# Double buffers for the packed values, a later sum of squares, and a refinement moved to VectorE

## What was changed

pk and pkg get a second buffer, used by even and odd batches in turn, each with its own semaphore for the store; a write now waits for the store two batches back. The sum across partitions of the first half (total) moves in step 5 from behind the first score matmuls to behind s1, the scores of the batch two ahead, and takes its mean later on VectorE. The inverse moves in step 6 behind the subtractions, and the low parts of the first weight chunk to the end of step 6. The refinement and the scaling move from GpSimd in step 6 to VectorE at the head of step 7; the splits follow into step 7. Semaphore declarations and final waits follow suit and are left out here.

```diff
-        ("p_sb", [P, 2, G, NP], F32), ("pk", [P, NE, D], F32), ("pkT", [P, G, NP], F32), ("pkg", [P, G, NP], F32))
+        ("p_sb", [P, 2, G, NP], F32), ("pk", [P, 2, NE, D], F32), ("pkT", [P, G, NP], F32),
+        ("pkg", [P, 2, G, NP], F32))
...
         def store_pk(b):
             sp.wait_ge(pk_done, b + 1)
-            sp.dma_start(pkd[b, :, :, :], pk[:, :, :]).then_inc(s.pk_stored, 16)
+            sp.dma_start(pkd[b, :, :, :], pk[:, b % 2, :, :]).then_inc(s.pk_stored[b % 2], 16)
             sp.wait_ge(pkg_done, b + 1)
-            sp.dma_start(pkgd[b, :, :, :], pkg[:, :, :]).then_inc(s.pkg_stored, 16)
+            sp.dma_start(pkgd[b, :, :, :], pkg[:, b % 2, :, :]).then_inc(s.pkg_stored[b % 2], 16)
...
         def front_pkg(b):
...
-            if b >= 1:
-                pool.wait_ge(s.pkg_stored, 16 * b)
+            if b >= 2:
+                pool.wait_ge(s.pkg_stored[b % 2], uses(b) - 16)
...
         front_pkg(0)
         for b in range(B):
-            if b == SCALE0_AT:
-                scale.refine(pool, nc.gpsimd, 0)
-                scale.scale(pool, nc.gpsimd, 0, 0)
+            if b == B - 1:
+                scale.split_lo(pool, 0, 0)
             for j in range(NU):
                 quotient(b, j)
             if b + 1 < B:
                 front_pkg(b + 1)
-            if b == SCALE0_AT:
-                scale.split_lo(pool, 0, 0)
...
                 copy_aT(act, b - 1, 1, ps[T2_BANKS[1]])
+            if b == B - 1:
+                scale.split_hi(act, 0, 0)
...
             if b == SUM0_AT:
                 scale.root(act, 0)
-            if b == SCALE0_AT:
-                scale.split_hi(act, 0, 0)
...
         def front_pk(b):
...
-            if b >= 1:
-                dve.wait_ge(s.pk_stored, 16 * b)
+            if b >= 2:
+                dve.wait_ge(s.pk_stored[b % 2], uses(b) - 16)
...
         def step(b):
-            if b == SUM0_AT:
-                scale.mean(dve, 0, ps[SS0_BANK])
             if b + 1 < B:
                 front_inverse(b + 1)
-            if b == SCALE0_AT:
-                scale.inverse(dve, 0)
+            if b == B - 1:
+                scale.refine(dve, nc.vector, 0)
+                scale.scale(dve, nc.vector, 0, 0)
             back_sub(b, 0)
             back_sub(b, 1)
             if b == B - 1:
...
             if b + 2 < B:
                 front_max(b + 2)
-            if b == B - 2:
-                chunk_lo(M0_AT[b])
+            if b == SUM0_AT:
+                scale.mean(dve, 0, ps[SS0_BANK])
+            if b == SCALE0_AT:
+                scale.inverse(dve, 0)
             if b + 1 < B:
                 front_pk(b + 1)
             back_sub(b, 2)
             back_sum(b, 1)
             back_sum(b, 2)
+            if b == B - 2:
+                chunk_lo(M0_AT[b])
...
             s2(b, 0)
-            if b == SUM0_AT:
-                scale.total(pe, 0, ps[SS0_BANK])
             if b + 1 < B:
                 t1(b + 1, 0)
...
             pe.wait_ge(lT_done, 2 * b + 2)
-            if b == SUM0_AT:
+            if b == SCALE0_AT:
                 pe.wait_ge(s.mean_done, 1)
             turn(b, 1)
...
                 s1(b + 2)
+            if b == SUM0_AT:
+
+                pe.wait_ge(sub2_done, NU * b + 2)
+                scale.total(pe, 0, ps[SS0_BANK])
```

More of the change, by code:

```diff
@@ L106, in __init__ @@
         self.a_stored = [sem("a_stored0"), sem("a_stored1")]
-        self.pk_stored, self.pkg_stored = sem("pk_stored"), sem("pkg_stored")
+        self.pk_stored = [sem("pk_stored0"), sem("pk_stored1")]
+        self.pkg_stored = [sem("pkg_stored0"), sem("pkg_stored1")]
         self.y_stored = sem("y_stored")
@@ L439, in sync @@
         sp.wait_ge(s.a_stored[0], 16)
-        sp.wait_ge(s.pk_stored, 16)
-        sp.wait_ge(s.pkg_stored, 16)
+        sp.wait_ge(s.pk_stored[0], 16)
+        sp.wait_ge(s.pkg_stored[0], 16)
         sp.dma_start(s.a_raw[:, 0, :, :], aTd[0, :, :, 0:HALF]).then_inc(s.a_in[0], 16)
@@ L466, in front_pkg @@
             pool.wait_ge(pkT_done, b + 1)
-            if b >= 1:
-                pool.wait_ge(s.pkg_stored, 16 * b)
-            nc.gpsimd.tensor_tensor(pkg[:, :, :], pkT[:, :, :], s.gain[:, :].unsqueeze(2).broadcast_to([P, G, NP]),
+            if b >= 2:
+                pool.wait_ge(s.pkg_stored[b % 2], uses(b) - 16)
+            nc.gpsimd.tensor_tensor(pkg[:, b % 2, :, :], pkT[:, :, :], s.gain[:, :].unsqueeze(2).broadcast_to([P, G, NP]),
                                     ALU.mult).then_inc(pkg_done, 1)
@@ L612, in front_pk @@
             dve.wait_ge(inv1_done, b + 1)
-            if b >= 1:
-                dve.wait_ge(s.pk_stored, 16 * b)
+            if b >= 2:
+                dve.wait_ge(s.pk_stored[b % 2], uses(b) - 16)
             src = ps[PK_BANK][:, 0:NE * D].rearrange("p (e n) -> p e n", n=D)
-            nc.vector.tensor_tensor(pk[:, :, :], src, inv1[:, :].unsqueeze(2).broadcast_to([P, NE, D]),
+            nc.vector.tensor_tensor(pk[:, b % 2, :, :], src, inv1[:, :].unsqueeze(2).broadcast_to([P, NE, D]),
                                     ALU.mult).then_inc(pk_done, 1)
@@ L735, in tp @@
             pe.wait_ge(pk_done, b + 1)
-            nc.tensor.transpose(ps[PK_BANK][:, 0:P], pk[:, :, :].rearrange("p e n -> p (e n)"),
+            nc.tensor.transpose(ps[PK_BANK][:, 0:P], pk[:, b % 2, :, :].rearrange("p e n -> p (e n)"),
                                 ident[:, :]).then_inc(tp_done, 1)
@@ L908, in half @@
                     if f == 10:
-                        sp.wait_ge(s.pk_stored, 16 * B)
-                        sp.wait_ge(s.pkg_stored, 16 * B)
+                        for turn in range(2):
+                            sp.wait_ge(s.pk_stored[turn], 8 * B)
+                            sp.wait_ge(s.pkg_stored[turn], 8 * B)
                     sp.dma_start(stage[:, f % 4, :], w_out[f, :, :]).then_inc(rest_in[f % 4], 16)
```

## The computation

```python
# q, k, v: (8, 8, 576, 64); p: (8, 8, 32, 64); all float32
def sm_attn(qq, kk, vv):
    s = scale * np.matmul(qq, kk.transpose(0, 1, 3, 2))
    s = s - np.max(s, axis=-1, keepdims=True)
    a = np.exp(s)
    a = a / (np.sum(a, axis=-1, keepdims=True) + 1e-09)
    return np.matmul(a, vv)
p_packed = sm_attn(p, k, v)
attn = sm_attn(q, p_packed, p_packed)
x = attn.transpose(0, 2, 1, 3).reshape(4608, 512)
# gated layer, d_ff 1536
rms = np.sqrt(np.mean(x * x, axis=-1, keepdims=True) + 1e-06)
xn = x / rms * rms_g
g = xn @ w_gate
x = (g * (1.0 / (1.0 + np.exp(-g))) * (xn @ w_val)) @ w_out
# second layer, d_ff 2048
h = x @ w_in
out = (h * (1.0 / (1.0 + np.exp(-1.702 * h)))) @ w_out2
```

## Baseline

| what | us |
|---|---|
| median of three runs | 1622.16 |
| lowest and highest run | 1620.43, 1622.53 |
| the profiled execution, its own time | 1622.98 |
| its span in the profile | 1621.0 |
| TensorE busy | 1575.3 (97%) |
| ScalarE busy | 590.6 (36%) |
| VectorE busy | 537.2 (33%) |
| GpSimd busy | 516.4 (32%) |
| loads and stores in the first 18 to 72 us | DMA share 1.00 to 1.02 |

### One profiled run, no edit

One profiled execution on the slowest core, in us unless ns is written; L12 is line 12 of the kernel. 1 busy time (PEld: TensorE's weight loads), 2 busy tenths in 40 slices (PEclk: granted clock), 3 DMA queues, 4 the chain that ended last, 5 costly groups with the idle time before them and its releaser, 6 DMA issues.

```text
span 1621.0 us, 26446 instructions
## 1 busy us (share of the span) xinstructions
PE 1575.3 (97%) x10520; PEld 1331.8 (82%) x10520; DVE 537.2 (33%) x992; ACT 590.6 (36%) x1172; POOL 516.4 (32%) x523
## 2 busy tenths in 40 slices
PE   6778999999999999999999999999999999999999
PEld 3446989898989898898988888888888888888887
DVE  3665444545454444444421212121121212121211
ACT  4555444444444444445433222222222223232322
POOL 1235433332323332334556222222222323222221
PEclk8879999999999999999999999999999999999999
DMA  9963100000000000011221101001010101010000
GB/s 373 360 246 119 47 26 23 26 22 17 15 22 25 22 18 22 25 48 48 87 93 52 53 0 40 12 0 52 0 52 0 52 0 52 0 52 0 26 0 26
DMA packets 40754, 87.23 MB, mean 54 GB/s; under 512 B 3072, under 2 KB 20480, under 8 KB 36864
## 3 DMA queue, kind: packets, MB, share of 16 engines
q1 hardware_dynamic: 40704, 86.52, 15.4%
HBM read 61.87 MB, written 24.64 MB: 53 GB/s over the span
## 4 chain that ended last, share of the span: by engine, by line
PE 54%; issue 28%; POOL 10%; DVE 3%; DMA 2%; ACT 1%; SPq 1%; POOLq 0%; DVEq 0%
PE ps L1065 19%; PE ps L1078 18%; POOL h_part L1226 9%; PE ps L1312 5%; PE ps L1320 5%; PE ps L219 3%; DMA pkd<-pk 2%; PE ps L128 1%; POOL x_part L262 1%; PE ps L684 1%; PE ps L743 0%; PE ps L153 0%; PE ps L754 0%; PE ps L710 0%; DVE sum L636 0%
## 5 line engine op out<-in xcount | busy, mean ns | idle before, releaser
L1065 PEld LDWEIGHTS ps<-h_part,w_rest 128*128 128x128 f32 x2304 | 313.4, 188 | 51.8 <-issue 50.0
L1226 POOL TENSOR_TENSOR h_part<-hid,h_part 128x512 fp32r<-128x512 f32 x144 | 188.6, 1310 | 521.8 <-ACT h_part L1249 521.8
L1065 PE MATMUL ps<-h_part,w_rest 128*128 128x288 f32 x2304 | 345.6, 299 | 0.0
L1078 PE MATMUL ps<-a_part,m_part 128*128 128x288 f32 x2304 | 337.2, 295 | 8.0 <-DVE hid L1032 5.1
L1078 PEld LDWEIGHTS ps<-a_part,m_part 128*128 128x128 f32 x2304 | 314.6, 188 | 12.6 <-DVE hid L1032 7.0
L1280 DVE TENSOR_TENSOR hid<-hid,ps 128x512 f32<-128x512 f32 x144 | 99.0, 688 | 615.9 <-ACT hid L1243 615.9
L947 POOL TENSOR_TENSOR h_part<-hid,h_part 128x288 fp32r<-128x288 f32 x192 | 158.2, 824 | 435.1 <-ACT h_part L987 435.1
L1243 ACT ACTIVATE hid<-ps 128x512 f32<-128x512 f32 x144 | 86.1, 598 | 419.6 <-PE ps L1312 419.6
L1032 DVE TENSOR_TENSOR hid<-hid,ps 128x288 f32<-128x288 f32 x192 | 86.5, 451 | 290.9 <-ACT hid L985 290.7
L987 ACT ACTIVATE h_part<-hid 128x288 fp32r<-128x288 f32 x192 | 85.3, 444 | 209.5 <-DVE hid L1035 209.5
L1320 PE MATMUL ps<-w_third,h_part 128*128 128x512 f32 x648 | 155.4, 391 | 0.8
(11 more groups left out here) (98 smaller groups left out, 1225.8 us busy)
## 6 DMA issues: line engine op xcount, KB each, us to landing
k<-kT SPq DMA_DIRECT2D x8, 1152.0 KB, 11.3
q<-qT SPq DMA_DIRECT2D x8, 1152.0 KB, 9.5
yT<-y_out SPq DMA_DIRECT2D x16, 576.0 KB, 3.1
x_raw<-yT SPq DMA_DIRECT2D x9, 1024.0 KB, 6.8
v<-v SPq DMA_DIRECT2D x8, 1024.0 KB, 11.6
stage<-w SPq DMA_DIRECT2D x32, 256.0 KB, 3.2
out<-o_out SPq DMA_DIRECT2D x8, 1024.0 KB, 5.0
w_gv<-w_gv SPq DMA_DIRECT2D x6, 1024.0 KB, 8.7
```

Source lines behind the costliest of these rows:

```text
L1065: last = nc.tensor.matmul(y_ps[:, k, 0:N], w_rest[:, f, at:at + P], h_part[:, f % R, h, 0:N], start=(f == 0 and j == 0), stop=(f == F - 1 ...
L1078: last = nc.tensor.matmul(bank, s.m_part[:, c, w, Q, at:at + P], s.a_part[:, h, a, Q, 0:N], start=(Q == 0 and j == 0), stop=(Q == NQ - 1 a ...
L1226: nc.gpsimd.tensor_tensor(h_part[:, f % R, 1, :], hid[:, f % R, :], h_part[:, f % R, 0, :].bitcast(F32), ALU.subtract).then_inc(h_lo, 1)
```

## On the chip

The edit saved 0.89% of the run time.

The changed kernel takes 1606.06 us (median of four runs, 1604.56 to 1607.75) against 1621.3 us (median of four) for the kernel before. The ratio is 0.9911, with an interval of 0.9896 to 0.9926: about 15 us less, and between 12 and 17 us by the interval.

A forecast was written before the change was run, and what follows sets the result against it. It took TensorE, almost always busy behind the first 128 us, to pass savings on one for one: about 14 us gained, less 1.5 us VectorE work and 1.5 us loads, net 11 us, giving 1611 us, range 1606 to 1616 us.

The forecast's parts named there:

- the two causes: First 128 us: VectorE waiting for the store of packed values, about 7 us; TensorE waiting for GpSimd's squares, about 4 us.
- what the steps saved reached the end: Behind the eight attention steps TensorE is busy almost without a break, so savings reach the end one for one.
- the two waits: VectorE's waits for the store, 7.2 us in all, and TensorE's 3.7 us for GpSimd's squares at step 5; both go.
- a store has a whole further step to land: Attention steps: with two buffers the store of packed values gets one more step, undisturbed 9.8 us, removing VectorE's 7.2 us.
- an excess of 15.5 us in steps 3 to 5: Three steps from 54.98 to 99.86 us take 44.9 us instead of 29.4; the two waits make most of it.
- the waits cost clock besides: Attention steps: idle time slows the same score matmuls from 0.72 to 1.21 us; estimated another 3 us over slowed groups.
- refinement and scaling on VectorE would cost 1.5 us in step 7: Head of step 7: six moved operations, 2.3 us, plus a chunk subtraction; counted 1.5 us after some slack.
- VectorE had some slack: Head of step 7: reason for counting 1.5 us where the six moved operations alone were put at 2.3 us.
- steps running ahead would meet data not yet landed: 54 to 72 us: DMA share 1.00 at 374 GB/s, so steps running ahead partly wait for loads; 1.5 us off.
- The strongest way to a slower kernel: Loads set the pace, waits return for q, k or v, step 7 adds about 2 us: 1624 us; slower 0.02.
- 7 + 4 + 3 - 1.5 - 1.5 = 11 us: Store waits 7, squares wait 4, clock 3; less VectorE work in step 7, 1.5, and data not yet landed, 1.5.
- The two deductions: 1.5 us for work moved to VectorE at the head of step 7, and 1.5 us for data not yet landed.

The follow-up runs named there:

- three kernels with the old order: The kernel before (1621.3 us), it with only the second buffers of pk and pkg (1611.72 us), and it with pk stored from ScalarE's queue (1614.01 us).

## Afterwards

### Why the prediction came out as it did

The prediction was 1611 us, within 1606 to 1616 us, and the measured 1606.06 us lies at the very edge of that. By the interval of the ratio the changed kernel takes 1604.4 to 1609.3 us, so that it came out inside and not just outside was luck. The direction and the two causes held, and what the steps saved reached the end but for 0.6 us. The size of the gain did not hold: 11 us forecast, 15.2 us measured.

The main cause of the outcome is the store of the packed values. With a single buffer, VectorE could not write the next pk until the last one had been stored, 7.2 us of waiting in two places. With the second buffers alone the kernel took 1611.72 us, 9.6 us less than before. The second cause is the sum of squares at the head of step 5, for which TensorE waited 3.7 us: with the new order alone, the later sum and the refinement on VectorE but a single buffer, the kernel took 1615.88 us, 5.4 us less.

Step by step:

- That the two waits would go was right. After the change no wait for a store and none for the squares is left in the trace. The reason given for the first, that a store has a whole further step to land, is right as well: with two buffers the stores took up to 15.2 us to land, longer than an undisturbed step of 9.8 us, and still nothing waited for them.
- The two waits were said to make most of an excess of 15.5 us in steps 3 to 5. That counts 1.4 us too many there: of the 7.2 us of waits for the store, 1.4 us lay in step 0 and 5.8 us in step 3. The gain from both waits is not touched by that. In the changed kernel steps 3 to 5 still take 32.9 us, 3.5 us more than three undisturbed ones.
- That the waits cost clock besides was right, and counted too low. The prediction took 3 us over both waits. Steps 0, 1 and 3 became 9.8 us shorter for 7.2 us of waiting, and step 5 became 5.8 us shorter for 3.7 us: 4.7 us on top of the waits. In these four steps TensorE's busy time fell from 42.1 to 36.6 us with the same work. The clearest case is step 1, which had no wait for a store and yet took 11.50 us before and 9.79 us after. It followed a wait of TensorE of 2.6 us, and its granted clock was 0.79 of 2.4 GHz before and 1.00 after, where TensorE was busy for 10.45 and 8.52 us; its second scores took 1.21 us and 0.72 us. The Trainium skill's page TensorE: Matmul & The Clock Gate, section What's actually happening, puts the array at 1.2 GHz after idle time and at 2.4 GHz when it has been busy; the 1.21 and 0.72 us of the same sixteen matmuls agree in direction, though not at a full factor of two.
- That refinement and scaling on VectorE would cost 1.5 us in step 7 was counted too high against the kernel before. Step 7 up to the third product of the gated layer took 14.59 us before and 14.65 us after. The operations took 2.64 us there (100.52 to 103.16 us), a little more than the 2.3 us of the prediction, and a chunk subtraction of 1.23 us came in ahead of them. But VectorE had stood idle for 3.3 us at this place before, 2.6 us of it for transposes of TensorE. The moved work filled just these gaps, and the next chunk subtraction, for which TensorE waits, starts 8.72 us into the step instead of 8.66 us. Nothing is left over: with six more operations behind the scaling, 3.87 us, the step grew by 3.96 us. The prediction said that VectorE had some slack and did not measure it. How near to nothing the cost is stays open within about 1 us: steps 6 and 7 together take 27.5 us in the changed kernel and took 26.3, 27.4 and 28.2 us in three kernels with the old order.
- That steps running ahead would meet data not yet landed, for which 1.5 us were taken off, was wrong. No wait for q, k or v appeared in the changed kernel, nor with the buffers alone. The prediction read a DMA share of 1.00 at 374 GB/s as a limit. In the same window the changed kernel moved 408 GB/s at a share of 1.02, so a share of 1.00 did not mean that no more could be moved. The Trainium skill's page Perfetto Trace Analysis, section Identifying the Most-Contended Engine, says to judge DMA by HBM utilization rather than by occupancy, which sixteen engines make misleading; this trace agrees, with 374 and 408 GB/s at shares of 1.00 and 1.02.
- The forecast had nothing for step 6, which became 0.8 us shorter, nor for the 0.6 us that the rest of the kernel gave back. In both the granted clock differed (0.87 and 0.99 in step 6; 0.87 and 0.74 in the first 13 us of the rest).
- The strongest way to a slower kernel, in which the loads set the pace and both waits return as waits for data, did not occur; the second buffers alone would have shown it and took 9.6 us off.

The sum in the numbers of the trace: 9.8 + 5.8 + 0.8 - 0.6 = 15.8 us between the spans, against 7 + 4 + 3 - 1.5 - 1.5 = 11 us forecast. The two deductions make 3 us of the gap, the clock most of what is left. How the clock's share divides between slower matmuls and the engines that wait for them was not tried.

### What to carry to other kernels

Where a single buffer is stored from a queue that also carries large loads, compare the time from writing to landing (15.5 us from the start of the write at the longest wait here) with the distance to the next write (9.8 us). Where the first is longer, add a buffer or give the store another queue. Both worked here; with another queue for one of two stores, a wait for the other (2.8 us) appeared. Before a cost moved to another engine is counted, add up the gaps of that engine ahead of the next result that others wait for: 3.3 us of gaps took in the moved work here, and the next 3.9 us were paid in full. And a stall on TensorE can cost more than its length: the four steps around 10.9 us of waits became 15.6 us shorter here.

### What the runs showed of the hardware

The DMA share stood at 1.00 at 374 GB/s and at 1.02 at 408 GB/s in the same window of 18 us (54 to 72 us). The faster kernel was further along and had issued its loads sooner; what made the rate differ was not tried.

A store of 64 KB issued from ScalarE's queue while the other queue was full of loads landed in 5.2 to 8.0 us, against 6.7 to 12.6 us behind the loads in the kernel before. One load of v took 1.92 us to issue there, and the store behind it was issued 3.0 us after its data were written. The Trainium skill's page DMA: Bandwidth & Descriptors, section Queues, rings and completion order, says that each DMA engine takes turns between queues, and that a completion signal still lands only after that engine's earlier writes in all queues. The landing sooner agrees with the first; that it did not fall below 5.2 us would fit the second, but these runs do not separate that from other loads on the same engines.

Six multiplications of 128x288 on VectorE, each waiting for the semaphore of the last, took 3.87 us in all. Four took 0.45 to 0.47 us, with about 0.02 us of issue between them; two took 0.94 us, and these two ran while GpSimd worked through two subtractions of the same size. In the changed kernel the four dependent operations of the refinement, with GpSimd idle, took 0.31 to 0.46 us each.

TensorE's granted clock was 0.78 to 0.81 of 2.4 GHz in steps 0, 1, 3 and 5 of the kernel before. In the changed kernel it was 0.84 in step 0 and 1.00 in the other three. The same sixteen score matmuls took 1.21 us in the slow stretches and 0.72 us in the fast ones.
